# A wait for the first q block ahead of the third and following input loads

**Profiler page.** How to read it: one execution, slowest core, us unless ns; L and a number is a source line. 1 busy time by engine, 2 the same in 40 slices (tenths; PEclk the granted TensorE clock), 3 DMA queues, 4 the chain that set the end, 5 groups by cost and what they waited for, 6 DMA issues and landing times.

```text
span 759.9 us, 12488 instructions
## 1 busy us (share of the span) xinstructions
PE 750.5 (99%) x4187; PEld 677.5 (89%) x4187; DVE 553.0 (73%) x865; ACT 387.0 (51%) x708; POOL 266.8 (35%) x280
## 2 busy tenths in 40 slices
PE   8989999999999999999999999999999999999998
PEld 8979999999999889888898889988988989889986
DVE  4788999999999777676677555556955556975554
ACT  4678888888888655343363222344440354423410
POOL 1351332233577522312565212234461244423000
PEclk9999999999999999999999999999999999999999
DMA  9824453444534013422111022111201111251002
GB/s 296 194 69 131 135 144 100 119 114 104 127 92 121 1 57 115 142 88 72 56 56 56 29 70 69 56 56 56 83 29 56 55 57 56 79 171 56 28 29 83
DMA packets 64043, 66.65 MB, mean 88 GB/s; under 512 B 6400, under 2 KB 53824, under 8 KB 64000
## 3 DMA queue, kind: packets, MB, share of 16 engines
q1 hardware_dynamic: 63856, 66.05, 30.5%
q10 hardware_dynamic: 144, 0.03, 0.0%
HBM read 42.27 MB, written 4.72 MB: 62 GB/s over the span
## 4 chain that ended last, share of the span: by engine, by line
PE 94%; DVE 3%; POOL 1%; ACT 1%; DMA 1%; issue 1%; SPq 0%; DVEq 0%; ACTq 0%
PE bank L1272 30%; PE bank L1250 25%; PE back L800 8%; PE back L814 4%; PE front L718 4%; PE back L816 4%; PE front L721 4%; PE bank L1176 2%; PE bank L1191 2%; PE bank L1222 2%; PE front L742 2%; PE back L825 1%; PE bank L1202 1%; PE back L778 1%; PE bank L1145 1%; DMA q_raw<-in_q_dram 1%
## 5 line engine op out<-in xcount | busy, mean ns | idle before, releaser
L1412 ACT ACTIVATE qT_hi<-h 128x768 fp32r<-128x768 f32 x52 | 44.0, 846 | 221.8 <-DVE h L1609 168.7
L1272 PE MATMUL bank<-w_hi,kT_hi 128*128 128x512 f32 x336 | 133.2, 396 | 0.0
L1272 PE MATMUL bank<-w_lo,qT_hi 128*128 128x512 f32 x336 | 132.6, 395 | 0.0
L1272 PE MATMUL bank<-w_hi,qT_hi 128*128 128x512 f32 x336 | 131.5, 391 | 0.1
L1250 PE MATMUL bank<-bc_lo,a_hi 128*128 128x384 f32 x364 | 122.5, 337 | 0.0
L1250 PE MATMUL bank<-bc_hi,a_hi 128*128 128x384 f32 x364 | 122.4, 336 | 0.0
L1250 PE MATMUL bank<-bc_hi,a_lo 128*128 128x384 f32 x364 | 121.8, 335 | 0.0
L1609 DVE TENSOR_TENSOR h<-bank,h 128x384 f32<-128x384 f32 x130 | 69.5, 551 | 53.5 <-PE bank L1250 53.5
L1084 POOL TENSOR_TENSOR a_raw<-a_raw 128x256 f32<-128x256 f32 x26 | 24.6, 945 | 235.6 <-DMA a_raw<-in_moe_w_ch_dram 235.6
L1597 DVE SCALAR_TENSOR_TENSOR kT_hi<-h,qT_hi 128x768 fp32r<-128x768 f32 x52 | 63.7, 1225 | 55.0 <-ACT qT_hi L1412 54.9
L656 DVE TENSOR_TENSOR pT_lo<-back,pT_hi 128x384 fp32r<-128x384 f32 x192 | 97.9, 551 | 5.4 <-ACT pT_hi L553 2.7
(11 more groups left out here) (172 smaller groups left out, 1406.4 us busy)
## 6 DMA issues: line engine op xcount, KB each, us to landing
a_raw<-in_moe_w_ch_dram SPq DMA_DIRECT2D x56, 256.0 KB, 3.1
w_raw<-in_moe_w_ch_dram SPq DMA_DIRECT2D x56, 256.0 KB, 2.7
Q<-qT_hi SPq DMA_DIRECT2D x64, 96.0 KB, 2.2
K<-kT_hi SPq DMA_DIRECT2D x64, 96.0 KB, 2.2
q_raw<-in_q_dram SPq DMA_DIRECT2D x8, 384.0 KB, 6.6
k_raw<-in_k_dram SPq DMA_DIRECT2D x8, 384.0 KB, 7.0
Q<-qT_lo SPq DMA_DIRECT2D x32, 96.0 KB, 2.1
K<-kT_lo SPq DMA_DIRECT2D x32, 96.0 KB, 2.1
```

The costliest lines, as they stand in the source:

```text
L1272: last = nc.tensor.matmul(acc[k][:, :], y[hs_at(n)][:, e, k * P:(k + 1) * P], w[n % 2][:, e, :], start=(start and i == 0), stop=(stop and ...
L1412: nc.scalar.activation(hs_hi[0][:, e, :], h[:, e, :], ACT.Relu).then_inc(hs_hi_made, 1)
```

**Timings so far.**

| | before |
|---|---|
| time, median of 3 runs | 761.1 us (760.86 to 763.4) |
| profiled execution | 762.35 us, span 759.9 us |
| TensorE matmul busy | 750.5 us, 99% of the span |
| VectorE, ScalarE, GpSimd busy | 553.0, 387.0, 266.8 us |
| granted TensorE clock, whole span | 1.00 |
| mean DMA rate, whole span and 0 to 30 us | 88 GB/s and 272 GB/s |

**Task.**

```python
batch, n_heads, seq, head_dim = (2, 8, 768, 64); n_clusters = 16
q_assign = np.argmax(np.einsum('bhsd,hcd->bhsc', q_n, c_n), axis=-1)
k_assign = np.argmax(np.einsum('bhsd,hcd->bhsc', k_n, c_n), axis=-1)
mask = q_assign[:, :, :, None] == k_assign[:, :, None, :]
scores = np.where(mask, scale * np.matmul(q, k.transpose(0, 1, 3, 2)), -1e9)
attn = softmax(scores); x = np.matmul(attn, v)
...
h = xt @ U @ V;                       u = x + h.T;  x = u + np.maximum(u @ w_ch1, 0) @ w_ch2
h = np.maximum(xt @ w_tok1, 0) @ w_tok2; u = x + h.T;  out = u + np.maximum(u @ w_ch1, 0) @ w_ch2
```

**Change tried.** Within the first eight loads, SyncE waits ahead of the third until the first block (q0) has landed, then issues the third to the eighth. Nothing else is changed.

```diff
-            for _, i, n in T_order[0:NPAIR]:
+            for at, (_, i, n) in enumerate(T_order[0:NPAIR]):
+                if at == 2:
+                    _, early, e = T_order[0]
+                    sp.wait_ge(raw_in[e][early % PAIRS], 16)
                 load_raw(i, n)
             for at, (_, i, n) in enumerate(T_order[NPAIR:]):
                 sp.wait_ge(raw_tr, T_place["T", i - PAIRS, n])
```

**After the run.** About level: a run takes 0.18% more time than it did.

| | before | after |
|---|---|---|
| time, median of 12 runs each | 761.17 us (760.86 to 763.4) | 762.9 us (761.1 to 765.33) |
| ratio | | 1.0018, 95% interval 1.001 to 1.0026 |
| profiled execution | 762.35 us, span 759.9 us | 763.45 us, span 761.5 us |
| granted TensorE clock, whole span | 1.00 | 0.998 |

The kernel became 1.7 us slower by the medians: a small loss, clear of the noise of these runs, where no change was forecast. The executions with the change spread: 8 of the 12 have a span of 759.5 us or more, the rest lie at 758.7 to 759.1 us. Their median span is 760.05 us, against 758.9 us of the kernel before in the later measurements, so about 1.1 us of the 1.7 us lies within the span.

What follows compares the result with a forecast made beforehand. In the first eight microseconds TensorE was taken as bound by the first blocks' arrival; -0.47 us (second q block) and +0.3 to +0.5 us (k block) nearly cancel, giving 760.9 us, range 759.2 to 763.0 us.

Steps and rivals of the forecast that it cites:

- the one behind the first blocks: After the second q block's load: TensorE waits for no further load, and later blocks arrive in time; no time change.
- After that, no load is waited for: Chain of waits: it runs through the second q block's load until 6.59 us, then through TensorE alone.
- they should still be in time: Blocks after the held-back k block: they follow 0.5 us apart and are used 1.7 us apart, so TensorE need not wait.
- a row for the loads of k: Profile row cited for k loads: median 7.0 us from issue to landing.
- The sum of the start: First blocks: -0.47 us at the second q block and +0.3 to +0.5 us at the k block nearly cancel.
- -0.47 us for the second q block: Second q block lands by about 5.5 us instead of 6.5 us; its transposes start up to 0.47 us sooner, near 6.1 us.
- +0.3 to +0.5 us for the k block: Held-back first k block lands near 8.0 us, 0.3 us after TensorE is ready; costs 0.3 to 0.5 us.
- The faster pace: Early transposes: six take 1.54 us, later 0.82 us; fewer gaps could bring this sooner, a new gap later, about 1 us.
- The strongest way to slower: Held-back k load takes 7.0 us, lands near 11.4 us; TensorE passes on 3.5 us: 765 us; slower by over 0.5%: 0.05.

**Why the prediction was wrong.**

The prediction said no change, 760.9 us within 759.2 to 763.0 us. The time, 762.9 us against 761.17 us, is inside that range and within 0.5%, but a loss of 0.18% (interval 0.10% to 0.26%) is clear of the noise of that measurement, and it came by a way that no term of the sum held.

**The main cause.** Holding back the third load lets the DMA queue run dry, and what is not moved then brings a transfer that TensorE needs 30 us later to the edge of being late, or over it. From 5 to 6 us the engines moved 83 GB/s, where the kernel before moved 324. By 12 us 2.80 MB had been moved instead of 3.38 MB. In the profiled execution, one of the slower half, the last operand of the first attention scores landed at 40.9 us, TensorE was ready at 38.73 us, and it idled for 2.33 us; the granted clock then fell to 0.50 from 44 to 46 us. Against the kernel with the wait ahead of the fifth load, in which the queue never ran dry, the first scores started 41.05 - 38.94 = 2.1 us later and a mark in a later stage came 56.70 - 54.02 = 2.7 us later; the spans, 761.5 and 758.9 us, differ by 2.6 us. So about 2.1 us is the late operand, about 0.6 us comes between the first scores and the mark, where the clock was low, and behind the mark nothing changes.

By these single traces the hole alone is about 2 us of the lateness. With the wait ahead of the fifth load the operand landed at 36.5 us; in three executions of the held-back start, one of them with work added behind, it landed at 38.5, 40.3 and 40.9 us. TensorE came to the first scores at 38.7 to 38.9 us in all four. So the hole takes most of a slack of 2.4 us, and what comes on top went with a slower queue: from 20 to 30 us it moved 230, 219 and 200 GB/s in these three. How late the first scores start is what the whole pays. In nine of the eleven traces of this case 719.8 to 720.1 us lie between their start and the end of the span; the others have 720.4 us, with the low clock, and 722.0 us, with the work added.

**The step that failed** is the one behind the first blocks, which the prediction put at nothing. It read from the kernel before that no load is waited for after the second q block ("After that, no load is waited for"), and held of the later blocks that "they should still be in time". Both were read from the loads of q and k alone, and behind the first k block they held for these. But nearly all transfers share one queue, and the one that mattered is no load of q or k: it is issued at 33 us, and TensorE's first scores wait for it. The prediction had a row for the loads of k and none for the end of the queue. Before the change this transfer landed at 37.7 us, 2.3 us ahead of the first scores; that slack, and what the held-back start takes of it, stood nowhere in the sum.

**That the queue was left out, not the start mis-priced, is what the runs show.** The same wait ahead of the fifth load moved 3.47 MB by 12 us, left TensorE no wait at the first scores and took 761.04 us against 760.93 us. With two useless transfers added, so that the slack was gone, the kernel with the held-back start lost 0.21%; its median span was 760.2 us, against 759.4 us with the same transfers and no wait. With the one-hot transfers, which carry the late operand, moved forward in the queue and hole and useless transfers left as they were, it was 759.4 us as well (ratio 0.9999). The Trainium skill, "DMA: Bandwidth & Descriptors", section "Queues, rings and completion order", says that each DMA engine takes the descriptors of a queue in order. The traces agree: moved ahead of 768 KB of other transfers, the two transfers into K2 took 2.2 us from issue to landing, where they took 5.2 us in the change as it stands; with the useless transfers, though, the move brought the operand only 0.5 us sooner.

**The sum of the start.** The forecast of -0.47 us for the second q block and +0.3 to +0.5 us for the k block was 0.4 to 0.5 us too slow at both places: the blocks were used at 5.69 and 7.48 us, where 6.1 and 8.0 us were forecast. But the 0.47 us was not there to be won. In three kernels with the first loads issued as before, TensorE used the second q block at 5.98 to 6.02 us without waiting; the 6.59 us was one execution of the kernel before, whose span, 759.9 us, was 1 us over that kernel's median elsewhere. The faster pace, too, came at different times in different executions.

**The strongest way to slower** had the k block landing at 11.4 us and a loss at the start. From its issue to its use the k block took 3.1 us, not 7.0: the 7.0 us was the median of eight loads of which most go out behind others, and this one went out into a queue that was nearly empty (83 GB/s from 5 to 6 us). The side was right and the place wrong.

**What stays open.** The size of the loss depends on the execution. In a second measurement the change cost 0.05%, with an interval that holds zero (-0.04% to 0.14%). Even so, 5 of its 11 spans were 759.5 us or more, as were 8 of 12 in the first, against 8 of 83 of the kernel before in the later measurements. The trace of the second measurement is of its fastest execution: the same hole, and the operand 0.3 us ahead of its use. Why the transfers from 20 to 30 us ran at 200 GB/s in one execution and at 230 GB/s in another was not found. The landing of the operand scatters without the wait, too: 38.2 and 40.0 us in two traces of the kernel before with the two useless transfers. So that the held-back start costs time rests on many executions; how much of one execution's lateness it makes is an estimate from single traces.

Whether the low clock follows from the idle time was not settled either. Filling the idle time with 2.1 us of transposes kept the clock at 1.00, but in that execution the idle time would have been 1.4 us, and after 0.99 and 1.10 us of idling in others the clock stayed at 1.00 as well. That work alone cost 2.1 us (763.36 against 761.25 us for the change without it), which agrees with a delay at the first scores being passed on in full.

**What to carry to other kernels.**

A wait on the queue that issues the transfers is paid in bytes not moved: take the dry time, turn it into bytes, and carry them to the next place where an engine waits for the end of the queue, however far away. There, compare with the slack (here 2.4 us, of which the dry time took about 2.0 us), and subtract what a queue with spare time makes up on the way. To let a first transfer land sooner, leave enough behind it that the engines stay busy until the next ones arrive; here two loads were too few and four were enough. And see in more than one trace whether there is something to win: without any wait the second q block was used at 5.98 to 6.02 us in three traces, and at 5.69 and 5.95 us with a wait.

**What the runs showed of the hardware.**

The rate of a full queue is not one number: at a DMA share of 1.11 the transfers of one kernel moved 200 GB/s from 20 to 30 us in one execution and 230 GB/s in another. One transfer of 48 KB behind such a queue landed at 38.2 us in one execution of a kernel and at 40.0 us in another. And the pace of TensorE at the start is not seen in the granted clock: the windows up to 12 us show 1.00, while the same six transposes of the second q block took 1.54 us in the profile before, 1.49 us in another kernel with the same loads, and 0.82 us after the change. After an idle time of 2.33 us the granted clock fell to 0.50, but only 1 us and more after TensorE had started again; after 1.10 us and 0.99 us it stayed at 1.00.
